# A low half moved from VectorE to GpSimd in two token tiles, twenty load buffers, and the two norms in the other order

### What is the reference?

```python
qn = q / (norm(q, axis=1) + 1e-6)        # q, k, v: (1, 6016, 256), f32
kn = k / (norm(k, axis=1) + 1e-6)        # the norm runs over the 6016 rows
s = kn.transpose(0, 2, 1) @ qn / tau     # 256 x 256
a = exp(s - s.max(-1)); a /= a.sum(-1) + 1e-9
x = v @ a                                # 6016 x 256
h = x @ w_in                             # 256 -> 2048
x = where(h > 0, h, exp(min(h, 0)) - 1) @ w_out
h = x @ w_in2
return (h * 1 / (1 + exp(-h))) @ w_out2
```

### Which lines change?

In tiles 0 and 1 VectorE's subtraction that forms the low part of a pair's g covers only the first of the pair's two f blocks; GpSimd subtracts the second (`second_normal_lo`), after the next pair's second exponential. Semaphore `u_lo2` counts GpSimd's halves, and what waited for `u_lo` waits for the one that it needs or for both. The q and k buffers go from 14 to 20; the six new ones lie in memory that is used later. The last sum of squares is made in two halves, q's first, and q's column sums, square root, addition and reciprocal come ahead of k's.

```diff
-NQ, NSQ = 14, 3
+NQ, NSQ = 20, 3
...
-        qk += [place(f"early_qk{b}", [P, 2, CHUNK, C], F32) for b in range(8, NQ)]
+        qk += [place(f"early_qk{b}", [P, 2, CHUNK, C], F32) for b in range(8, 14)]
+        qk += [place(f"early_qk{b}", [P, 2, CHUNK, C], F32, at_y + 4 * KB * (b - 13)) for b in range(14, 18)]
+        qk += [place(f"early_qk{b}", [P, 2, CHUNK, C], F32, at_vt + 4 * KB * (b - 18)) for b in range(18, NQ)]
...
-        PE_STEPS = ["k_sum", "q_sum"] + [f"exp_T{i}" for i in range(CB)]
-        ACT_STEPS = ["sqrt_table", "k_norm", "q_norm", "exp_table", "exp0", "aT_hi0", "exp1", "aT_hi1"]
-        DVE_STEPS = ["minus_tau", "k_tau", "rk", "q_eps", "rq", "score0", "min0", "sum_eps0", "rsum0",
+        PE_STEPS = ["q_sum", "k_sum"] + [f"exp_T{i}" for i in range(CB)]
+        ACT_STEPS = ["sqrt_table", "q_norm", "k_norm", "exp_table", "exp0", "aT_hi0", "exp1", "aT_hi1"]
+        DVE_STEPS = ["minus_tau", "q_eps", "rq", "k_tau", "rk", "score0", "min0", "sum_eps0", "rsum0",
...
+            def second_normal_lo(ph, k):
+
+                n = one_pair(ph, k)
+                pool.wait_ge(u_hi, n + 1)
+                if n + 1 < 2 * PAIRS:
+                    pool.wait_ge(u_act, 2 * n + 4)
+                else:
+                    pool.wait_ge(z_p5, 1)
+                part = lambda x: gpn[k % 2][:, x, 1, 0:ph.n]
+                pool.tensor_tensor(part(1), raw_units(ph, k)[:, 1, :], part(0).bitcast(F32), ALU.subtract).then_inc(u_lo2, 1)
+
+            for ph in ONE:
+                for k in range(PAIRS):
+                    second_normal_lo(ph, k)
...
+            act.wait_ge(x_pe, at_pe["q_sum"])
+            act.activation(q_ps[:, 0:C], q_ps[:, 0:C], ACT.Sqrt).then_inc(x_act, 1)
             act.wait_ge(x_pe, at_pe["k_sum"])
             act.activation(k_ps[:, 0:CB], k_ps[:, 0:CB], ACT.Sqrt).then_inc(x_act, 1)
-            act.wait_ge(x_pe, at_pe["q_sum"])
-            act.activation(q_ps[:, 0:C], q_ps[:, 0:C], ACT.Sqrt).then_inc(x_act, 1)
...
-                    act.wait_ge(u_lo, one_pair(*two_before) + 1)
+                    act.wait_ge((u_lo, u_lo2)[i], one_pair(*two_before) + 1)
...
-                dve.tensor_tensor(sq_sum[:, :, 0, :], sq_sum[:, :, 0, :], sq_sum[:, :, 1, :], ALU.add).then_inc(c_acc, 1)
+                for x in (Q, K):
+                    dve.tensor_tensor(sq_sum[:, x, 0, :], sq_sum[:, x, 0, :], sq_sum[:, x, 1, :], ALU.add).then_inc(c_acc, 1)
...
+            step("q_eps", lambda: dve.tensor_scalar(rq[:, :], q_ps[:, 0:C], EPS_NORM, None, ALU.add),
+                 (x_act, at_act["q_norm"]), after="minus_tau")
+            step("rq", lambda: dve.reciprocal(rq[:, :], rq[:, :]))
...
-            step("q_eps", lambda: dve.tensor_scalar(rq[:, :], q_ps[:, 0:C], EPS_NORM, None, ALU.add),
-                 (x_act, at_act["q_norm"]), after="minus_tau")
-            step("rq", lambda: dve.reciprocal(rq[:, :], rq[:, :]))
...
-                part = lambda x: gpn[k % 2][:, x, :, 0:ph.n]
-                dve.tensor_tensor(part(1), raw_units(ph, k), part(0).bitcast(F32), ALU.subtract).then_inc(u_lo, 1)
+                part = lambda x: gpn[k % 2][:, x, 0, 0:ph.n]
+                dve.tensor_tensor(part(1), raw_units(ph, k)[:, 0, :], part(0).bitcast(F32), ALU.subtract).then_inc(u_lo, 1)
...
-                pe.wait_ge(c_acc, NCH + 2)
+                pe.wait_ge(c_acc, NCH + 3)
...
             def q_sum():
 
+                pe.wait_ge(c_acc, NCH + 2)
...
+            q_sum()
             k_sum()
-            q_sum()
...
                     pe.wait_ge(u_lo, one_pair(ph, k) + 1)
+                    pe.wait_ge(u_lo2, one_pair(ph, k) + 1)
```

More of the change, by code:

```diff
@@ L141, in build @@
         cursor[0] = at_win1
-        qk += [place(f"early_qk{b}", [P, 2, CHUNK, C], F32) for b in range(8, NQ)]
+        qk += [place(f"early_qk{b}", [P, 2, CHUNK, C], F32) for b in range(8, 14)]
+        qk += [place(f"early_qk{b}", [P, 2, CHUNK, C], F32, at_y + 4 * KB * (b - 13)) for b in range(14, 18)]
+        qk += [place(f"early_qk{b}", [P, 2, CHUNK, C], F32, at_vt + 4 * KB * (b - 18)) for b in range(18, NQ)]
+        assert at_y + 20 * KB <= at_gp
         qk_parts = [place(f"early_qk_parts{b}", [P, 2, 2, CHUNK, C], F32R) for b in range(N_PARTS)]
@@ L205, in build @@
         u_hi = sem("one_pair_hi")
-        u_lo = sem("one_pair_split")
+        u_lo, u_lo2 = sem("one_pair_split"), sem("one_pair_second_split")
         p1_down = sem("one_pair_down")
@@ L915, in relu_11 @@
                     act.wait_ge(u_lo, 2 * PAIRS - 1)
+                    act.wait_ge(u_lo2, 2 * PAIRS - 1)
                 act.activation(raw[:, H11, 0:p.n], bank_11[:, 0:p.n], ACT.Relu, scale=-1.0).then_inc(z_relu11, 1)
@@ L951, in relu_second @@
                     act.wait_ge(u_lo, 2 * PAIRS)
+                    act.wait_ge(u_lo2, 2 * PAIRS)
                 act.activation(raw[:, H12:H22 + 1, 0:p.n], h2[:, :, 0:p.n], ACT.Relu, scale=-1.0).then_inc(z_relu2, 1)
@@ L1180, in score_min @@
                     s_sb[:, i, :], s_ps[i][:, 0:C], col(RK + i), rq[:, :], ALU.mult, ALU.mult),
-                    (c_mm, BOTH + i + 1), after="rq")
+                    (c_mm, BOTH + i + 1), after="rk")
                 step(f"min{i}", lambda: dve.tensor_reduce(col(MIN + i), s_sb[:, i, :], op=ALU.min, axis=AX.X))
@@ L1185, in reciprocal_sum @@
                 step(f"sum_eps{i}", lambda: dve.tensor_scalar(col(SUM + i), col(SUM + i), EPS_SUM, None, ALU.add),
-                     (x_act, at_act[f"exp{i}"]), after="rq")
+                     (x_act, at_act[f"exp{i}"]), after="rk")
                 step(f"rsum{i}", lambda: dve.reciprocal(col(RSUM + i), col(SUM + i)))
@@ L1192, in aT_lo @@
                     block[:, 1], by_block(h_ps[i][:, 0:C]), block[:, 0].bitcast(F32), ALU.subtract),
-                    (x_act, at_act[f"aT_hi{i}"]), after="rq")
+                    (x_act, at_act[f"aT_hi{i}"]), after="rk")
             def a_w_lo(n):
```

### What did one profiled run look like?

One profiled execution on the slowest core, in us unless ns is written; L12 is line 12 of the kernel. 1 busy time (PEld: TensorE's weight loads), 2 busy tenths in 40 slices (PEclk: granted clock), 3 DMA queues, 4 the chain that ended last, 5 costly groups with the idle time before them and its releaser, 6 DMA issues.

```text
span 974.5 us, 13278 instructions
## 1 busy us (share of the span) xinstructions
PE 965.9 (99%) x4593; PEld 857.0 (88%) x4593; DVE 802.1 (82%) x947; ACT 764.5 (78%) x1134; POOL 102.5 (11%) x91
## 2 busy tenths in 40 slices
PE   9999999999999999999999999999999999999998
PEld 8888888888888888889999888888888888888997
DVE  6779889888888888887996788878878878878866
ACT  6687778888798888788888777867777777877864
POOL 6810000000000000000000111111111111111110
PEclk9999999999999999999999999999999999999999
DMA  9920301301302302202223223514514424332432
GB/s 348 353 44 1 66 22 23 109 22 44 103 22 45 101 0 56 88 1 53 78 65 84 79 97 104 124 66 135 124 61 141 103 82 120 102 98 83 118 103 76
DMA packets 138946, 86.31 MB, mean 89 GB/s; under 512 B 114176, under 2 KB 123392, under 8 KB 138752
## 3 DMA queue, kind: packets, MB, share of 16 engines
q1 hardware_dynamic: 138272, 84.99, 29.9%
q10 hardware_dynamic: 608, 0.49, 0.2%
HBM read 67.24 MB, written 18.22 MB: 88 GB/s over the span
## 4 chain that ended last, share of the span: by engine, by line
PE 91%; DVE 3%; DMA 2%; issue 1%; ACT 1%; SPq 1%; DVEq 0%; ACTq 0%
PE banks L1823 39%; PE banks L1916 33%; PE banks L1936 6%; PE banks L1696 5%; PE banks L1955 4%; PE banks L1805 4%; DMA early_qk<-k 2%; DVE early_square_sums L1125 1%; SPq L528 1%; DVE h_second_tile L1435 0%; DVE m_sum L1584 0%; PE banks L1715 0%; DVE g_sums_parts L1555 0%; ACT x_difference_parts L815 0%; ACT g_raw L952 0%
## 5 line engine op out<-in xcount | busy, mean ns | idle before, releaser
L1823 PE MATMUL banks<-x_difference_parts,a_w_in 128*128 128x512 f32 (+1 forms) x1056 | 281.2, 375 | 0.7 <-DVE h_second_tile L1435 0.5
L1916 PE MATMUL banks<-g_parts,w_out_parts 128*128 128x512 f32 (+1 forms) x960 | 228.2, 374 | 0.0
L1823 PEld LDWEIGHTS banks<-x_difference_parts,a_w_in 128*128 128x128 f32 x1056 | 198.8, 189 | 26.9 <-DVE h_second_tile L1435 3.6
L1823 PE MATMUL banks<-x_plain_parts,a_w_in 128*128 128x512 f32 (+1 forms) x792 | 211.1, 375 | 1.0 <-ACT banks L899 0.7
L1916 PEld LDWEIGHTS banks<-g_parts,w_out_parts 128*128 128x128 f32 x960 | 181.4, 189 | 20.6
L1823 PEld LDWEIGHTS banks<-x_plain_parts,a_w_in 128*128 128x128 f32 x792 | 149.0, 189 | 21.4 <-ACT banks L899 2.2
L704 POOL TENSOR_TENSOR g_parts<-g_raw,g_parts 128x512 fp32r<-128x512 f32 (+1 forms) x48 | 62.7, 1305 | 842.8 <-ACT g_parts L944 469.5
L1435 DVE TENSOR_TENSOR h_second_tile<-banks,fifth_product 128x1024 f32<-128x1024 f32 (+1 forms) x88 | 105.5, 1199 | 46.2 <-PE banks L1823 45.7
L1916 PE MATMUL banks<-g_parts,w_forms 128*128 128x512 f32 (+1 forms) x576 | 138.1, 376 | 0.0
L1916 PEld LDWEIGHTS banks<-g_parts,w_forms 128*128 128x128 f32 x576 | 108.9, 189 | 13.3
L1469 DVE TENSOR_TENSOR g_parts<-g_raw,g_parts 128x1024 fp32r<-128x1024 f32 (+1 forms) x88 | 105.4, 1197 | 10.7 <-ACT g_parts L962 7.5
(11 more groups left out here) (151 smaller groups left out, 1424.1 us busy)
## 6 DMA issues: line engine op xcount, KB each, us to landing
w_forms<-w_forms SPq DMA_DIRECT2D x23, 896.0 KB, 5.0
w_forms<-w_forms SPq DMA_DIRECT2D x24, 512.0 KB, 3.9
early_qk<-q SPq DMA_DIRECT2D x23, 256.0 KB, 7.5
early_qk<-k SPq DMA_DIRECT2D x22, 256.0 KB, 7.8
y_raw<-y_rows SPq DMA_DIRECT2D x10, 512.0 KB, 3.1
y_loaded<-y_raw SPq DMA_DIRECT2D x40, 128.0 KB, 3.0
out<-out_tile SPq DMA_DIRECT2D x40, 128.0 KB, 3.4
v_in<-v SPq DMA_DIRECT2D x36, 128.0 KB, 3.5
```

Source lines behind the costliest of these rows:

```text
L1823: mm = pe.matmul(dst[:, 0:p.n], weights(x), by_turns(tokens(y)), start=start and n == 0, stop=n == len(PARTS) - 1, skip_group_check=True)
L1916: mm = pe.matmul(y_bank(a, c)[:, 0:p.n], weights, by_turns(p.gp[:, y, h, 0:p.n]), start=first_of_bank, stop=last_of_bank)
```

### What were the times without the change?

| | us |
|---|---|
| median of 3 runs (lowest, highest) | 975.93 (975.32, 976.36) |
| profiled execution, its time; its span | 976.43; 974.5 |
| TensorE busy (PE), share of the span | 965.9 (99%) |
| VectorE (DVE), ScalarE (ACT), GpSimd (POOL) busy | 802.1, 764.5, 102.5 |
| VectorE busy, 75 to 90 us (inside tile 0) | 14.54 of 15.00 |
| TensorE busy, 120 to 150 us (end of tile 1, first pair of tiles) | 29.41 of 30.00 |
| TensorE waiting for q or k chunks, 0 to 150 us | 0.2 |
| granted TensorE clock, mean | 0.999 of full speed |

### What was expected?

The prediction took TensorE to bound the kernel where the change acts; 0.55 us from the head plus 0.1 us at the handover, about 0.65 us less, gave 975.3 us, range 974.0 to 976.4.

### Faster or slower?

New time over old: 1.0019, so close to no change.

| | before | after |
|---|---|---|
| median time, us (16 runs each) | 976.03 (975.32 to 977.89) | 978.24 (977.08 to 978.98) |
| ratio of the times | | 1.0019 (95% interval 1.0013 to 1.0026) |
| span of the profiled execution, us | 974.5 | 975.1 |
| median span, us | 974.0 (75 runs beside the experiments) | 975.2 (16 runs) |
| median of time less span, us | 2.0 to 2.1 (the same 75) | 3.0 |

The kernel became slower by 2.2 us. About 1.2 us of that is a longer span; about 0.9 us is time of the execution that lies outside the span of the profiled instructions.

What follows compares the result with a forecast made beforehand.

Steps and rivals of the forecast that it cites:

- 1.5 us to spare: Tile 0 pair: GpSimd's half done near 95.2 us, the down products needing it begin at 96.76.
- The rival in the prediction: Tiles 0 and 1: GpSimd's half delayed, each of 16 pairs waits some 0.3 us, about 980.5 us; slower had chance 0.08.
- The head: Program start, up to the first score half: swapped norms save about 0.55 us net, within two TensorE waits, 0.9 us together.
- The tiles: Nothing to win inside pairs; at the handover to the pairs of tiles 0.59 us is idle, 0.1 us counted as gain.

Runs made afterwards that it cites:

- the head alone: Twenty q and k buffers and q's norm first, VectorE forming the whole low part, against the kernel before: 975.61 us, ratio 0.9994.

### Why was the prediction wrong?

The prediction was 975.3 us, 0.65 us less; measured were 2.2 us more. It gave "slower by over 0.2%" a chance of 0.08 and "within 0.2%" 0.80; the change is slower by 0.19%, clear of noise, and above the range's 976.4.

**The main cause: GpSimd's half is late at the start of tile 0.** With that part of the change alone the kernel took 978.01 us against 976.13, with a span of 975.1 against 974.0. The prediction had read one pair in the middle of tile 0 and found 1.5 us to spare; that reading was right for that pair, and the step that failed was to carry it to all sixteen pairs, the first ones too. The down products come two pairs behind the up products. In the middle of a tile TensorE does two other pairs' down products between a pair's up products and its own down products; for the first pair there are none. TensorE reached the first down product at 65.10 us, while the next pair's second exponential, which GpSimd waits for, ended at 64.90 and GpSimd's 128x512 at 66.31. It waited 1.31 us once. In a variant where a single wait ahead of the down products was left, the profile named GpSimd's half as the releaser of the same 1.3 us. With the first pair's low part back on VectorE the wait moved to the second pair and shrank to 0.74 us, and the span fell from 975.2 to 974.5. The stall is not made up later, since TensorE is full behind it.

Most of GpSimd's delay is a wait that the change itself wrote: the high part that it needs was done at 63.23 us, 1.67 us before the exponential that it was told to wait for, and the data do not need that exponential. The last of the 16 pairs has no such exponential to wait for; there GpSimd started 0.09 us behind the high part, ran beside VectorE's own half and took 1.78 us. By these numbers, as an estimate, the first half without that wait would have ended near 65.1 us, just as TensorE got there. No run tried it.

The rival in the prediction had the right engine and the wrong form: it let each of 16 pairs wait some 0.3 us. There was one wait of 1.3 us. A slowing beside VectorE was not its cause: the first half took 1.27 us, and VectorE's g a median of 1216 ns both with and without GpSimd beside it.

**The head.** The prediction took 0.55 us from the chain of norms and scores and let TensorE gain it out of two waits: 0.5 us for the summed squares ahead of the norm's products and 0.4 us for the first exponential. For the second this held in part: the wait ahead of the first exponential's transpose is 0.4 us in all six profiles with the old order of the norms, and 0.2 us or too small to be listed in the four with the new one. The first has no fixed size: the wait for the summed squares is 0.5 us before, but 0.3 and 0.6 us or not listed at all in five other kernels with the old order (one profile each), and with the new order it is absent twice, 0.4 us once and 0.9 us once. So the pair of profiles, before and after, overstates the gain: the first up product starts 0.95 us earlier (57.78 to 56.83), but it starts anywhere from 56.65 to 58.03 with the old head and from 56.51 to 58.38 with the new order. Medians say 0.3 us: the head alone had a span of 973.7 against 974.0, and a time of 975.61 against 976.13 (ratio 0.9994, 0.9985 to 1.0002, so not clear of noise). About as much again is lost later, in the 0.3 us wait for VectorE's second-tile sum near 600 us that every profile with the new order of the norms has (four of four) and none with the old one (none of six). Gain and later loss together come near 0.55 us; with a wait of the sum that comes and goes, that is in part luck. Why the later wait appears was not tried.

**The tiles.** The 0.1 us counted at the handover to the pairs of tiles was not there (TensorE busy 29.41 of 30.00 before and after). VectorE was relieved by 2.4 us from 75 to 90 us, and TensorE was full in both: the relief was worth nothing here.

**The sum inside the span** adds up between fixed points of the profiles. From the first up product to the first transpose of the last rows it is 909.10 us before (57.78 to 966.88), 909.42 with the head alone, 910.39 with GpSimd's half alone and 910.75 with the whole change (56.83 to 967.58): 0.32 and 1.29 add up to 1.61 of 1.65 us. The head's gain lies ahead of these points.

**Outside the span.** The prediction counted nothing there; about 0.9 us of the loss is there. Time less span was 2.0 to 2.1 us in the median before and 3.0 after. What runs show, in medians: with the change at the head alone, twelve more semaphores in it, the time outside was 1.8 us; with 32 instructions that do no work added to GpSimd's list 2.1; with a second wait ahead of the down products, 8 instructions more for TensorE, 2.1; with both lists longer and none of the work moved 3.0; with the work moved and TensorE's list as before 2.05. So it goes with what was added to the two lists together, not with the late halves; whether their length counts or what was added was not separated. It is not the same in each run: it was over 2.3 us in 12 of 16 runs of the change, in 9 of 11 with both lists longer, and in 10 of 75 of the kernel before. Why, stays open.

### What carries over to other kernels?

When work moves to a slower engine, check its slack at the first one or two turns of a pipeline, where fewer other products lie between the producer and the consumer, and not only in a steady turn. Look, too, at whether a wait that the new step was given, and not the step's own duration, makes it late: here the step took 1.27 us and had stood ready for 1.67 us. Relief of an engine that TensorE does not wait for was worth nothing here, so the one wait that it brought decided the sign. For effects of some tenths of a per cent compare medians of spans and intervals between fixed points; a single pair of profiles showed 0.95 us where medians showed 0.3, and a wait of 0.5 us that one profile shows can be absent from the next.

### What did the hardware show that was not expected?

Adding a few instructions to two engines' lists lengthened the execution by about 1 us outside the profiled span. In two of the profiles, of GpSimd's half alone and of the change with the first pair on VectorE, an instruction fetch lies behind the end of the span; here the former, span 975.4 us, 977 to 978 us (packets, MB, share of the engines' time):

```profile
q8 instruction: 1, 0.02, 7.4%
```

These two executions had 2.8 and 3.2 us outside the span; the other eight, without such a fetch, had 1.8 to 2.1. That goes together; it does not show which engine fetched, or that the fetch is the cause. The Trainium skill, "Runtime: NRT & Kernel Launch", section "Instruction fetch mechanics", says that each engine's instructions are refilled in blocks of 16 KiB. The profile before agrees for this queue, 0.59 MB in 36 fetches. The same section calls the cost of a block's boundary mostly hidden; if the fetch is the cause here, it is not hidden at the end of a program.

Beside VectorE's g, which reads one operand from PSUM, GpSimd's 128x512 subtraction ran at its own speed, with a median of 1286 ns; VectorE's half subtraction took 693 ns where the whole had taken 1226 ns. The last of the 16 is the exception (ns, least, median, most):

```profile
L711 POOL TENSOR_TENSOR g_tile_parts<-g_raw_of_tile,g_tile_parts x16: 1273/1286/1780, 65.0 to 139.0; 128x512 fp32r<-128x512 f32 x16
```

It starts at 138.99 us, 0.05 us after VectorE's own half, which reads both operands from SBUF, and takes 1.78 us. So it does in all three profiles where it started so; where it was made to wait for VectorE's half it took 1.28 us. In the other direction VectorE's sums of two SBUF operands that began before GpSimd's half had ended took 1.27 us instead of 1.22 (L1262 at 90.56 us and L1267 at 95.74). TensorE did not wait for either.
